# First MoE: transposes of the attended rows in two row tiles, six blocks to a group

### What does this kernel compute?

```python
a = softmax(q @ k.T / 8 + bias)          # 4 x 8 heads, 768 tokens, local window of 96 and 8 global keys
x = (a @ v) as [3072, 512]
logits = x @ phi                         # first MoE: 32 slots = 8 experts x 4
d = softmax(logits, over tokens); slot_input = d.T @ x
slot_out[e] = relu(slot_input[e] @ w1[e]) @ w2[e]
x = softmax(logits, over slots) @ slot_out
e = argmax(x @ w_gate)                   # second MoE: one expert for each token
out = gate * (relu(x @ w1[e]) @ w2[e])
```

### What does the change do?

Each block is now turned in two halves of 64 tokens. A half is a transpose of its own (64 partitions in, 64 columns out), one in TensorE's rows 0 to 63 and one in rows 64 to 127, and the two write to two different PSUM banks. A group is six blocks, so it takes 12 transposes and fills 384 columns in each of two banks; there are two groups in a round and two pairs of banks. One copy takes a group from both banks (768 columns) and puts the halves back in the order of the tokens. The same amount of PSUM is used. The places of `lt_copy`, `exps`, `largest` and `shift` in the orders of VectorE and ScalarE are moved to go with the new count of groups. The rest of the kernel stays.

```diff
--- before.py
+++ after.py
@@ -775,7 +775,9 @@
     SETT = TT // 2
     QT4 = SETT // REP
     TW = QT4 * P
-    QUADS = SETT // 4
+    HALVES = 2
+    GT = SETT // HALVES
+    HALF = P // 2
     EG = NE // REP
     sb(st, "ext_place", [P, EXT, WSIZE])
     XL = sb(st, "XL", [P, TT * P])
@@ -806,7 +808,9 @@
     y_parts = last[:, F + D:F + 2 * D]
     hsz = last[:, 2 * F:4 * F].rearrange("p (e c s) -> p e c s", e=NE, s=SLOTS)
 
-    XTp = [psum(st, f"XTp{i}", [P, 512]) for i in range(DC)]
+    XTq = psum(st, "XTp", [P, DC, 512])
+    XTp = [XTq[:, i, :] for i in range(DC)]
+    pair_of = [XTp[0:2], XTp[2:4]]
     Up = [psum(st, f"Up{i}", [P, 512]) for i in range(2)]
     Lp = psum(st, "Lp", [P, 2, 512])
     Mp = XTp[0]
@@ -901,23 +905,24 @@
     def soft_pe(pe):
         def turn(k, q):
 
-            n = k * QUADS + q
-            if n >= len(XTp):
-                pe.wait_ge(*copied(n - len(XTp)))
+            n = k * HALVES + q
+            if n >= 2:
+                pe.wait_ge(*copied(n - 2))
             which, c = divmod(k, DC)
-            for i in range(4):
-                t = which * SETT + q * 4 + i
-                if k < DC and i == 0 and q == 0:
-                    pe.wait_ge(attended, ATTENDED[0])
-                if k == DC and i == 0 and q == 0:
-                    pe.wait_ge(attended, ATTENDED[1])
-                mm = pe.transpose(XTp[n % len(XTp)][:, i * P:(i + 1) * P], X[:, t, c * P:(c + 1) * P], ident[:])
+            if q == 0 and c == 0:
+                pe.wait_ge(attended, ATTENDED[which])
+            for i in range(GT):
+                for r in range(2):
+                    rows = slice(r * HALF, (r + 1) * HALF)
+                    mm = pe.transpose(pair_of[n % 2][r][:, i * HALF:(i + 1) * HALF],
+                                      X[rows, which * SETT + q * GT + i, c * P:(c + 1) * P], ident[rows, rows],
+                                      tile_position=(r * HALF, 0))
             mm.then_inc(x_turned, 1)
 
         def logits(k):
 
             which, c = divmod(k, DC)
-            for n in range(k * QUADS, (k + 1) * QUADS):
+            for n in range(k * HALVES, (k + 1) * HALVES):
                 pe.wait_ge(*copied(n))
             for g in range(REP):
                 mm = pe.matmul(Up[which][g * SLOTS:(g + 1) * SLOTS, 0:TW], phi_sb[:, c, :],
@@ -1016,7 +1021,7 @@
             pe.wait_ge(small_loaded, 32)
             pe.wait_ge(rsel_ready, 2 * REP - 2)
             for k in range(2 * DC):
-                for q in range(QUADS):
+                for q in range(HALVES):
                     turn(k, q)
                 if k == DC + 1:
                     largest(0)
@@ -1028,7 +1033,7 @@
                     inputs(range(0, TT // XSLOTS))
             logits(2 * DC - 1)
 
-            for n in range(2 * DC * QUADS - len(XTp), 2 * DC * QUADS):
+            for n in range(2 * DC * HALVES - 2, 2 * DC * HALVES):
                 pe.wait_ge(*copied(n))
 
             inputs(range(TT // XSLOTS, SETT))
@@ -1062,14 +1067,19 @@
         for _ in range(3):
             pe.matmul(Mp[:, 0:P], ident[:], ones[:], start=True, stop=True)
 
+    def turned_pair(n):
+
+        return XTq[:, 2 * (n % 2):2 * (n % 2) + 2, 0:GT * HALF].rearrange("p r (t h) -> p r t h", h=HALF)
+
     def copy_group(eng, copy, n):
 
-        k, q = divmod(n, QUADS)
+        k, q = divmod(n, HALVES)
         eng.wait_ge(x_turned, n + 1)
         if k >= 2:
 
             eng.wait_ge(parts_done, k - 1)
-        copy(XT[:, k % 2, q * 512:(q + 1) * 512], XTp[n % len(XTp)][:]).then_inc(copied(n)[0], 1)
+        copy(XT[:, k % 2, q * GT * P:(q + 1) * GT * P].rearrange("p (t r h) -> p r t h", r=2, h=HALF),
+             turned_pair(n)).then_inc(copied(n)[0], 1)
 
     @block.scalar
     def _(act):
@@ -1085,11 +1095,11 @@
             nc.scalar.activation(Dw[:, which * SETT:(which + 1) * SETT, :], Dw[:, which * SETT:(which + 1) * SETT, :],
                                  ACT.Exp).then_inc(d_exp2, 1)
 
-        for n in range(1, 2 * DC * QUADS, 2):
-            if n == (DC + 1) * QUADS:
+        for n in range(1, 2 * DC * HALVES, 2):
+            if n == (DC + 1) * HALVES + 1:
                 lt_copy(0)
             copy_group(act, nc.scalar.copy, n)
-            if n == (DC + 3) * QUADS - 2:
+            if n == (DC + 1) * HALVES + 1:
                 exps(0)
         lt_copy(1)
         exps(1)
@@ -1166,11 +1176,11 @@
             v.tensor_reduce(dsums[:, which, :], Dw[:, which * SETT:(which + 1) * SETT, :].rearrange("p t s -> p s t"), AX,
                             ALU.add).then_inc(summed, 1)
 
-        for i in range(0, 2 * DC * QUADS, 2):
+        for i in range(0, 2 * DC * HALVES, 2):
             copy_group(dve, v.tensor_copy, i)
-            if i == (DC + 1) * QUADS - 1:
+            if i == DC * HALVES:
                 largest(0)
-            if i == (DC + 2) * QUADS - 2:
+            if i == (DC + 1) * HALVES:
                 shift(0)
         sum_up(0)
         largest(1)
```

### What does the profiler show before the change?

One profiled execution on the slowest core, in us unless ns is written; L12 is line 12 of the kernel. 1 busy time (PEld: TensorE's weight loads), 2 busy tenths in 40 slices (PEclk: granted clock), 3 DMA queues, 4 the chain that ended last, 5 costly groups with the idle time before them and its releaser, 6 DMA issues. The chain is left out here.

```text
span 434.4 us, 9342 instructions
## 1 busy us (share of the span) xinstructions
PE 417.0 (96%) x3000; PEld 348.6 (80%) x3001; DVE 236.5 (54%) x797; ACT 209.7 (48%) x416; POOL 208.0 (48%) x213
## 2 busy tenths in 40 slices
PE   8999999999999999998987999999999999999993
PEld 7899999999999998643323877688888888888883
DVE  6667777776776776656200587765332333333332
ACT  3887878878888864322010007273333333233332
POOL 4899999999999920001001011144344443333331
PEclk9999999999999999999996999999999999999998
DMA  7856989899977379569995476711111111111120
GB/s 218 300 219 247 405 339 400 334 380 315 377 270 248 91 253 384 195 221 366 388 388 198 137 288 239 272 38 60 60 60 60 60 43 54 54 54 60 45 52 27
DMA packets 29110, 89.07 MB, mean 205 GB/s; under 512 B 3408, under 2 KB 5968, under 8 KB 29072
## 3 DMA queue, kind: packets, MB, share of 16 engines
q1 hardware_dynamic: 25456, 78.47, 48.7%
q0 software_dynamic: 3296, 9.70, 7.0%
q10 hardware_dynamic: 320, 0.42, 0.4%
HBM read 80.72 MB, written 8.13 MB: 205 GB/s over the span
## 5 line engine op out<-in xcount | busy, mean ns | idle before, releaser
L543 ACT ACTIVATE shared<-shared,nm 128x256 f32<-128x256 f32 (+1 forms) x192 | 83.7, 484 | 30.4 <-DVE nm L656 30.2
L466 PE MATMUL O<-V,PTs 128*128 128x65 f32 x704 | 90.1, 269 | 0.0
L656 DVE CUSTOM_DVE_ANT_0 shared<-S,TA 128x256 f32<-128x256 f32 (+1 forms) x192 | 68.8, 396 | 34.7 <-PE S L439 32.0
L466 PEld LDWEIGHTS O<-V,PTs 128*128 128x128 f32 x704 | 86.5, 191 | 1.2 <-issue 1.0
L1658 PE MATMUL Yq<-w2h,hh 128*128 x200 | 79.9, 400 | 0.5 <-issue 0.5
L1659 PE MATMUL Yq<-w2l,hh 128*128 x200 | 78.2, 391 | 0.0
L1660 PE MATMUL Yq<-w2h,hl 128*128 x200 | 78.1, 391 | 0.0
L401 POOL TENSOR_TENSOR kl<-k_raw,kh 128x816 fp32r<-128x816 f32 x30 | 57.9, 1929 | 4.3 <-ACT kh L558 2.4
L1971 DVE SCALAR_TENSOR_TENSOR hl<-Gp,hh 128x512 fp32r<-128x512 f32 x56 | 37.8, 687 | 35.3 <-ACT hh L1771 35.3
L397 POOL TENSOR_TENSOR qs<-q_raw,qs 64x768 fp32r<-64x768 f32 x30 | 54.7, 1824 | 2.4
L448 PE MATMUL PT<-ident,shared 128*128 128x128 f32 x352 | 54.7, 274 | 0.0
(11 more groups left out here) (256 smaller groups left out, 569.2 us busy)
## 6 DMA issues: line engine op xcount, KB each, us to landing
mem<-in_moe_w SPq DMA_DIRECT2D x9, 2048.0 KB, 12.2
ext<-in_moe_w SPq DMA_DIRECT2D x6, 2048.0 KB, 15.5
V<-in_v SPq DMA_DIRECT2D x16, 715.0 KB, 6.7
k_raw<-in_k SPq DMA_DIRECT2D x13, 816.0 KB, 7.2
q_raw<-in_q SPq DMA_DIRECT2D x13, 768.0 KB, 4.5
xmem<-in_moe_w SPq DMA_DIRECT2D x2, 2048.0 KB, 8.3
w2h<-in_moe_w SPq DMA_DIRECT2D x1, 2048.0 KB, 10.5
w2l<-in_moe_w SPq DMA_DIRECT2D x1, 2048.0 KB, 15.9
```

The source lines that it names most:

```text
L466: mm = pe.matmul(O[grp % 2][:, at:at + VC], PTs[:, par, (h * kbs + kb) * P:(h * kbs + kb + 1) * P], V[buf][:, h, vb, :], start=(n == 0), s ...
L543: nc.scalar.activation(Pb[:, par, h, 0:width(g)], Pb[:, par, h, 0:width(g)], ACT.Exp, bias=nm[:, par, h:h + 1], scale=-1.0).then_inc(exp_d ...
L656: v.tensor_tensor_reduce(Pb[:, par, h, 0:w], S[par][h][:, 0:w], tab, -SCALE, HUGE, ALU.add, ALU.min, nm[:, par, h:h + 1]).then_inc(biased, 1)
```

### How long did it take before?

| | before |
|---|---|
| median of three runs | 436.22 us (434.85 to 436.76) |
| profiled execution | 436.15 us, span 434.4 us |
| TensorE busy | 417.0 us, 96% of the span |
| VectorE busy | 236.5 us, 54% |
| ScalarE busy | 209.7 us, 48% |
| HBM traffic | 205 GB/s over the span |

### What happened to the run time?

New time over old: 0.9963, so close to no change.

| | before | after |
|---|---|---|
| median | 436.23 us (434.75 to 437.34, 20 runs) | 434.0 us (432.15 to 438.54, 20 runs) |
| ratio | | 0.9963, 95% interval 0.9947 to 0.9978 |
| profiled execution | 436.15 us, span 434.4 us | 434.04 us, span 432.3 us |
| first transpose to the first expert's product | 168.30 to 197.25: 28.95 us | 168.10 to 194.12: 26.02 us |

The kernel became faster by 0.37% by the ratio; the medians are 2.2 us (0.51%) apart and the means 1.7 us (436.17 and 434.44 us, 0.40%), since a few of the runs after the change are much longer than the rest. The stretch that was changed became shorter by 2.93 us.

What follows compares the result with a forecast made beforehand. TensorE was taken to set the pace where the change acts. Gains of 2 to 2.7 us in rounds 0 to 4, 0.5 us in the middle and 0.3 us at the end, together about 3.0 us, gave 433.3 us, range 431.2 to 437.0.

Steps and rivals of the forecast that it cites:

- The likeliest case: Whole kernel: faster by over 0.5%, chance 0.58; within 0.5% had 0.31 and slower 0.11.
- What bounds the stage: Turning rounds of 2.24 us: TensorE sets the pace, with transposes 1.46 us and logits 0.78 us; VectorE and ScalarE don't.
- The limit by the copies: Turning rounds: with VectorE's copy at 0.96 us and two pairs of banks, a round can't fall under about 1.65 us.
- The reading of the pace: Whole-block transposes: the 0.105 us between them is the passing of the identity's 128 columns.
- The way to be slower that was feared: Transposes: weight loads set the 0.105 us and go one after the other, adding 3.8 us, 440 us; slower had chance 0.11.
- the step that led to this reading: Attention's 65-column matmuls come every 0.123 us, paced by their 0.191 us load; a transpose's load is 0.05 us shorter.
- two tiles at work at once: Half transposes: half the columns, in two tiles working simultaneously, take 0.3 to 0.6 us from each round's transposes.
- The size of 0.055 to 0.08 us for a pair: Turning: the forecast time for a pair of half transposes, against 0.105 us for a whole block.
- Rounds 0 to 4: First rounds of the turning: shorter transposes were to win 2 to 2.7 us together.
- The middle: Where the first set's maximum and exponentials sit in the orders of three engines: a gain of 0.5 us.
- the end: End of the turning, where the last copy is longer: a gain of 0.3 us.
- That it reaches the end: Turning to kernel's end: the gain of about 3.0 us carries through, as first `inputs` and weights waiting for them come earlier.

### Why was the prediction right, and where it was not?

**The time.** 433.3 us was forecast with a range of 431.2 to 437.0, and 434.0 us was measured. The direction holds. The likeliest case was a gain of over 0.5%, and the gain was 0.37% by the ratio of the runs, with an interval of 0.22 to 0.53%, and 0.51% by the medians.

**What bounds the stage: right.** TensorE was said to set the pace of the turning and the copies to keep up. Rounds went from 2.24 to 1.68 us, by just the 0.56 us that the transposes became shorter (1.46 to 0.90 us), with the logits at 0.78 us as before. The limit by the copies was estimated at 1.65 us for a round (turn a group, copy it, give its two banks free), and it was nearly met: VectorE's copy ended 0.09 us before the next loads. So by this estimate a still faster transpose would win next to nothing in the steady rounds.

**Main cause: half transposes pass far faster.** A whole block of 128 rows and 128 columns took 0.105 us; a half of 64 rows and 64 columns takes 0.030 us when the halves of the two row tiles go by turns. From the first transpose to the first expert's product the kernel took 28.95 us before and takes 26.02 us now. A kernel with the same groups of six but whole blocks took 29.78 us, and one with the halves, but one tile after the other within a group, 27.08 us. So the groups cost 0.83 us, the halves by themselves win 2.70 us, and the turns of the two tiles another 1.06 us: 2.93 us in all, where 3.0 us were forecast.

**The reading of the pace: right as far as it was tried.** The 0.105 us was put down to the passing of the identity's 128 columns and not to the loading of weights. Extra transposes with only 64 columns of weights, but the whole identity, took 0.107 us each. The way to be slower that was feared, loads of 128 columns that set the pace one after the other (440 us), didn't come: such loads followed every 0.030 us. The Trainium skill, in "TensorE: Matmul & The Clock Gate", section "Step-by-step: what each phase is for", says that the time of a weight load goes by its count of columns and not of rows. For one load the trace agrees that rows don't count (0.139 us for 64 rows, 0.140 for 128) and that fewer columns take less, if by far not half (0.111 us for 64 columns, 0.141 for 128). It shows too that this is not the pace. How much of a half's speed comes from 64 columns and how much from 64 rows wasn't tried apart, nor was the step that led to this reading, that the attention's products follow at 0.123 us because of their loads.

**Why halving pays: the step that was partly wrong.** The gain was put down to two tiles at work at once. It is mostly there without that: halves in one tile after the other come every 0.037 us, 0.075 us for a block, and by turns every 0.030 us, 0.060 us for a block. The size of 0.055 to 0.08 us for a pair was right, but for the larger part for another reason: a half alone costs about a third of a whole (0.037 against 0.105 us), not half. That the size came out was luck in this respect. Why a half costs so little isn't shown. The Trainium skill, in "TensorEngine Tiling (Array Packing)", section "Key Properties", states that tiles load weights and multiply in parallel. The trace is in keeping with it: 24 halves take 0.90 us by turns and 1.07 us in order.

**The parts of the sum.** Rounds 0 to 4 were to win 2 to 2.7 us and won 1.75 (10.48 to 8.73 us). The three steady ones won 1.69 us, as expected, but the second round waited 1.18 us for the first copy, since there are two pairs of banks in place of four single banks, and the first two rounds together won only 0.06 us. This start-up, 0.70 us of the 0.83 us that groups of six cost with whole blocks, wasn't in the sum. The middle, with the first set's maximum and exponentials, won 0.84 us for 0.5 forecast, the end 0.34 us for 0.3. That the total came so close, 2.93 us for 3.0, is luck: the misses cancel.

**That it reaches the end: the step that failed in part.** The whole gain was to reach the end, since the weights that wait for room in SBUF come earlier with the stage. The lead was 3.13 us at the first expert's product, the same at the last weights of the first MoE and 3.21 us when the second MoE's first weights arrived, so the weights did move with the stage. But it was 2.20 us at the next expert's weights and 2.1 us at the end. In between the granted clock was at 0.50 (1.2 GHz) from 265 to 268 us, products came every 0.43 us in place of 0.23, and the stretch from the second MoE's first weights to the next expert's took 17.11 us. In two variants that kept their clock there it took 15.47 and 15.49 us. So the fall cost about 1.6 us in this profile; the lead fell by only 1.0 us, as the kernel before took 16.10 us for the stretch at the full clock, with waits of its own. The prediction took the clock as it was and had no term for it. The clock worked the other way as well: after the first MoE's longest wait it stayed at 0.50 for a shorter time than before, the lead grew to 4.27 us, and the wait for the second MoE's weights took that back. Runs of like mean clock lie further apart than the medians' 2.2 us: with 0.990 to 0.992 the changed kernel took 432.31 us in the median (3 runs) and the kernel before 435.55 us (21 runs), and with 0.987 to 0.989 it was 434.04 us (11 runs) against 436.50 us (18 runs).

**What sets off that fall is not settled.** After the change TensorE waits 1.85 us for the second MoE's weights where it waited 0.78 us. Shortening the wait to 1.13 us with four extra products on TensorE left the fall in place (17.11 us again, a median of 433.91 us). Filling it wholly with eight removed the fall in the profile, but they ended 1.1 us late, for a median of 434.53 us. And the variant with one tile after the other, with a wait of 1.10 us and no extra products, had no fall. Each is one profile, and whether the length of the wait decides stays open. The spread grew with the change, from 2.6 to 6.4 us between the lowest and the highest of 20 runs: three of them had a mean clock of 0.98 or less and took 436.75 to 438.54 us. The median of the other 17 is 433.61 us.

### What carries over to other kernels?

Where transposes set the pace of TensorE, cut them by rows into half-height tiles and let the tiles take turns: 0.060 us in place of 0.105 for a block of float32. Then look whether the copies keep up with the shorter round; here they did by 0.09 us. Count the start-up when banks are merged into fewer, larger groups, since the second round may wait for the first copy even if the steady rounds don't. In a kernel with stretches at the lower clock, forecast a stage's gain and the total's apart, and judge a mechanism by the stage in the trace, not by the total.

### What was not expected of the hardware?

- A transpose of 64 rows and 64 columns passes in 0.037 us when six follow in the same row tile, about a third of a whole one (0.105 us), not half.
- The length of one weight load (139 ns for a half, 140 ns for a whole block) says nothing here of the pace at which they follow (0.030 and 0.105 us).
- The granted clock can be at half for some 3 us while TensorE is busy throughout, after idle stretches of 1.13 and 1.85 us about 10 us earlier, and stay full in another variant after one of 1.10 us.
